# Where the list products of the next selection stand among the result products

**Profiler page.** How to read it: one execution, slowest core, us unless ns; L and a number is a source line. 1 busy time by engine, 2 the same in 40 slices (tenths; PEclk the granted TensorE clock), 3 DMA queues, 4 the chain that set the end, 5 groups by cost and what they waited for, 6 DMA issues and landing times.

```text
span 1721.5 us, 35963 instructions
## 1 busy us (share of the span) xinstructions
PE 1609.6 (94%) x12878; PEld 1477.2 (86%) x12878; DVE 1111.5 (65%) x2316; ACT 680.1 (40%) x1329; POOL 494.8 (29%) x489
## 2 busy tenths in 40 slices
PE   3989999999999999999999985898989898989998
PEld 1878888865999999999999974797979797979998
DVE  1554455546667676676767667968686868685741
ACT  1223332330566666676666600313231323232341
POOL 3111213300443434434344203031313131313152
PEclk7999999996999999999999996999998999999999
DMA  8886867772344444444444402020202020202220
GB/s 212 211 204 194 247 197 174 185 260 103 87 142 127 136 135 123 139 121 144 132 126 136 115 8 77 5 86 25 86 25 87 25 89 22 88 22 92 67 61 30
DMA packets 117265, 195.57 MB, mean 114 GB/s; under 512 B 15402, under 2 KB 93894, under 8 KB 113374
## 3 DMA queue, kind: packets, MB, share of 16 engines
q1 hardware_dynamic: 94990, 142.11, 27.0%
q0 software_dynamic: 22176, 52.08, 11.7%
HBM read 139.95 MB, written 54.19 MB: 113 GB/s over the span
## 4 chain that ended last, share of the span: by engine, by line
PE 76%; DVE 17%; DMA 3%; issue 2%; SPq 1%; ACT 0%; POOLq 0%; POOL 0%; DVEq 0%; ACTq 0%
PE ps L1261 16%; PE ps L1242 15%; PE ps L1338 11%; PE ps L1324 7%; PE ps L1094 6%; PE ps L1301 3%; DVE region_b L638 3%; PE ps L1280 2%; DVE hidden_low L1907 2%; PE ps L1079 2%; PE ps L1119 2%; PE ps L1062 2%; PE ps L1105 2%; PE ps L1216 2%; PE ps L1140 1%
## 5 line engine op out<-in xcount | busy, mean ns | idle before, releaser
L1016 POOL DMA_INDIRECT region_a<-rows_mixed,rows_of_tile_now x92 | 136.9, 1488 | 375.9 <-DVE rows_of_tile_now L1832 243.5
L1031 POOL DMA_INDIRECT region_b<-rows_after_moe,rows_of_expert x80 | 97.2, 1215 | 504.8 <-DVE rows_of_expert L740 482.9
L1261 PE MATMUL ps<-tile_w_high,tile_hidden_high 128*128 128x264 f32 x736 | 213.0, 289 | 0.0
L1242 PE MATMUL ps<-tile_x_high,tile_w_high 128*128 128x256 f32 x736 | 209.2, 284 | 2.1 <-issue 2.1
L1242 PE MATMUL ps<-tile_x_low,tile_w_high 128*128 128x256 f32 x736 | 209.2, 284 | 0.0
L1242 PE MATMUL ps<-tile_x_high,tile_w_low 128*128 128x256 f32 x736 | 209.1, 284 | 0.0
L1261 PE MATMUL ps<-tile_w_low,tile_hidden_high 128*128 128x264 f32 x736 | 209.1, 284 | 0.0
L1261 PE MATMUL ps<-tile_w_high,tile_hidden_low 128*128 128x264 f32 x736 | 208.9, 284 | 0.0
L1338 PE MATMUL ps<-expert_w_high,hidden_high 128*128 128x256 f32 (+1 forms) x640 | 192.8, 301 | 0.0
L1849 DVE TENSOR_TENSOR tile_w_low<-region_a,tile_w_high 128x1024 fp32r<-128x1024 f32 x92 | 113.9, 1239 | 119.0 <-ACT tile_w_high L1485 118.9
L1338 PE MATMUL ps<-expert_w_low,hidden_high 128*128 128x256 f32 (+1 forms) x640 | 186.4, 291 | 0.0
(11 more groups left out here) (251 smaller groups left out, 4012.6 us busy)
## 6 DMA issues: line engine op xcount, KB each, us to landing
region_a<-in_moe_w SPq DMA_DIRECT2D x46, 1024.0 KB, 5.3
region_c<-in_moe_w SPq DMA_DIRECT2D x16, 1024.0 KB, 6.3
rows_after_moe<-region_a SPq DMA_DIRECT2D x46, 260.0 KB, 2.6
region_b<-stage_out SPq DMA_DIRECT2D x80, 128.0 KB, 10.6
stage_out<-region_a POOLq DMA_DIRECT2D x80, 128.0 KB, 5.3
region_b<-in_moe_w SPq DMA_DIRECT2D x8, 1024.0 KB, 11.0
stage_out<-region_b SPq DMA_DIRECT2D x24, 320.0 KB
region_a<-stage_out SPq DMA_DIRECT2D x24, 320.0 KB
```

The lines of the kernel that those rows point to most:

```text
L1016: pool.indirect_dma_start(xs[:, s, :], None, rows1, bass.IndirectOffsetOnAxis(ap=idx_now[:, s:s + 1], axis=0), bounds_check=TP * GC, oob_i ...
L1031: pool.indirect_dma_start(xg[0:m, q, :], None, rows2, bass.IndirectOffsetOnAxis(ap=list_i[0:m, q:q + 1], axis=0), bounds_check=NT * P - 1, ...
L1242: last = pe.matmul(ps[:, 1 + f // 2, f % 2 * TR:(f % 2 + 1) * TR], w[:, k, f * P:(f + 1) * P], x[:, k, :], start=(n == 0), stop=(n == len( ...
L1261: last = pe.matmul(ps[:, 5 + s, 0:DG], h[:, f, s * P:(s + 1) * P], w[:, f, :], start=(f + n == 0), stop=(f == KF - 1 and n == 2))
```

**Timings so far.**

| | before |
|---|---|
| median of 3 runs | 1725.37 us (1723.83 to 1734.56) |
| profiled execution | 1723.26 us, span 1721.5 us |
| mean granted TensorE clock | 0.958 of full speed |
| TensorE busy | 94% of the span |
| VectorE busy | 65% |
| ScalarE busy | 40% |
| GpSimd busy | 29% |
| list products (L1301) | 736, last at 1640.7 us |
| chain that ended last, TensorE's share | 76% |
| of it, result products (L1338) | 11% |
| of it, list products (L1301) | 3% |

**Computes.**

```python
def _moe2_ref(x, w_gate, w1, w2):
    N, D = x.shape                    # 9984, 256
    E = w_gate.shape[1]               # 8; w1 is (8, 256, 1024), w2 is (8, 1024, 256)
    cap = N // E
    logits = x @ w_gate
    order = np.argsort(-logits.flatten())
    assigned = -np.ones(N, dtype=np.int64)
    counts = np.zeros(E, dtype=np.int64)
    for idx in order:
        tok, e = (int(idx) // E, int(idx) % E)
        if assigned[tok] >= 0 or counts[e] >= cap:
            continue
        assigned[tok] = e
        counts[e] += 1
        ...
    out = np.zeros((N, D), dtype=np.float32)
    for e in range(E):
        mask = assigned == e
        h = np.maximum(x[mask] @ w1[e], 0.0)
        out[mask] = h @ w2[e]
    return out
```

**Change tried.** A piece of list products can be issued in parts. The first part of a piece waits for the one-hot matrix, and the last one signals that the piece is summed. The pieces are cut into 20 groups (5, 5, 5, 5, 4 for a piece of 24, and 5, 5, 5, 5, 2 for one of 22). One group follows each block of three result products, from tile 3, block 2 (where the first piece stood before) to tile 5, block 5. Before, the four pieces followed the blocks (3, 2), (3, 6), (4, 3) and (5, 0).

```diff
-            def select_list_sum(s, g):
-                pe.wait_ge(s_oneh, s * LCH + g + 1)
+            def select_list_sum(s, g, at=0, many=LP):
                 lo, hi = LPIECES[g]
-                for c in range(lo, hi):
+                if at == 0:
+                    pe.wait_ge(s_oneh, s * LCH + g + 1)
+                for c in range(lo + at, min(lo + at + many, hi)):
                     last = pe.matmul(ps[:, 6, 64:64 + 2 * QT], row1h[:, g % 3, :, c - lo], lst[:, :, :, c],
                                      start=(c == 0), stop=(c == NT - 1))
-                last.then_inc(s_lstp, 1)
+                if lo + at + many >= hi:
+                    last.then_inc(s_lstp, 1)
...
-                    if hops and (q, f) in LISTS:
-                        select_list_sum(k + 1, LISTS.index((q, f)))
+                    if hops and 0 <= q * KF + f - LIST_FROM < len(LIST_STEPS):
+                        select_list_sum(k + 1, *LIST_STEPS[q * KF + f - LIST_FROM])
...
-            LISTS = [(3, 2), (3, 6), (4, 3), (5, 0)]
+            LIST_FROM = 3 * KF + 2
+            LIST_STEPS = [(g, at, 5) for g, (lo, hi) in enumerate(LPIECES) for at in range(0, hi - lo, 5)]
```

**Forecast.** The prediction took TensorE to bound the kernel where the change acts. Returns adding 8 us and clock drops giving back 11 us summed to about -3 us, so 1722 us, range 1714 to 1733 us.

**Outcome.** Change in run time: +0.61%.

| | before | after |
|---|---|---|
| median | 1724.08 us, 18 runs (1717.58 to 1734.56) | 1733.51 us, 18 runs (1722.78 to 1746.07) |
| profiled execution, span | 1721.5 us | 1734.3 us |
| mean granted TensorE clock | 0.958 | 0.961 |

The ratio is 1.0061, with a 95% interval of 1.0039 to 1.0084: the change made the kernel slower, by about 10 us. It was forecast to be about 3 us faster, at 1722 us. The mean clock rose a little, as hoped, and the time rose all the same.

A forecast was written before the change was run, and what follows sets the result against it.

The forecast's parts named there:

- The direction of the returns: TensorE, seven expert stages: 20 returns from list to result products instead of 4, 0.07 us each, unhidden, adding 8 us.
- The gain from the clock: TensorE, seven expert stages: clock drops cost 13 us; with five small products between full ones most go, 11 us back.
- TensorE's wait for VectorE's first one-hot piece: Start of each stage's first list products: the 0.91 us wait stays, since the first group begins at the same place.
- The later end of the list: List ends 1.8 us later; VectorE had 2.33 us to spare before splitting next tokens, so the stage's end stays.
- a way to a slower time, 1736 us: TensorE's list stretch: thin work for 14 us; returns cost 8 us, longer drops some 3 us; no separate chance given.
- the sum of two terms: Whole kernel: 8 us for returns minus 11 us from the clock, about -3 us, giving 1722 us.

**Why the prediction was wrong.**

The main cause of the slower time is the number of returns from list products (20 columns) to result products (256 columns) on TensorE. Each costs 0.11 us, and the change makes 20 of them in each of seven expert stages where there were 4. The part of a stage that the change touches went from 22.84 to 24.66 us where the clock took nothing, 12.7 us for seven stages. Moved three blocks of result products later in both kernels, so that TensorE waits in neither, the groups of five cost 1.8 us a stage more than the bursts of 22 and 24, with the granted clock at 1.00 through all seven stages of both. That isolates it. The clock gave back only 4.4 us of the 12.7, and 8.3 us were left in the profiled pair; the medians differ by 9.4.

**The direction of the returns was right, their price was too low.** The prediction counted 112 more returns and took 0.07 us for each, from one block of fifteen result products behind a burst (1.87 us against 15 x 0.12), so 8 us in all. Two things were left out. A block of three in the changed kernel takes 0.45 us against 0.36, so the return itself is 0.08 to 0.09; the 0.07 was the small difference of two rounded lengths of nearly 2 us, and it was multiplied by 112. And a group of five list products takes 0.37 us and not 0.35. The sum is 0.11 us, and the missing 0.04 on 112 returns is worth about the 4.7 us between 8 and 12.7.

**Why a return costs anything** is argued, and not shown by a run of its own. The Trainium skill, in "TensorE: Matmul & The Clock Gate", in the part on what happens when a matmul is issued, says that the load of the next weights is pulled ahead and runs while the present matmul streams, and under "LDWEIGHTS" gives it a time by its columns, 128 / 1.2, an estimate of 107 ns by that page. The loads recorded here last longer and overlap one another: 0.23 us for the first result product behind a group, 0.19 for the others. By the page's picture a list product of 20 columns, which takes 0.07 us, would leave too little streaming to hide that load. The trace is in keeping with it, but does not prove it: the load starts 0.07 us ahead of its product where the others start 0.11 to 0.12 ahead, and the first result product takes 0.20 us to hand over where the others take 0.12. A change of data type from bf16 to f32 is not needed for it. In the kernel before, the first result product behind two short f32 products takes as long, 0.21 us to the next start:

```profile
1378.99 0.28 PE L1295 MATMUL ps<-region_c,before 128*128 128x2 f32 x2
1379.13 0.37 PE L1338 MATMUL ps<-expert_w_high,hidden_high 128*128 128x256 f32 x1
1379.34 0.28 PE L1338 MATMUL ps<-expert_w_low,hidden_high 128*128 128x256 f32 x1
```

**The gain from the clock was right in kind and too large.** The prediction read that the clock fell in six of seven stages before, for 13 us (12.5 by the whole stages), and expected the groups to give back 11 of it. In the profiled execution they removed all falls but one. What was not seen is how long that one lasts. The forecast counted falls and took it that each costs what it did before, 1 to 3 us; the one that stayed cost 8.1 us, since the clock went to 0.50 two microseconds into the groups and stayed there for 24 us, until the groups were over. So 4.4 us came back in place of 11. With the list products moved three blocks earlier and the wait ahead of them doubled to 2.0 us, the clock fell in six of seven stages with the groups of five, for 6.6 to 8.1 us each; with the bursts it fell in all seven, for 1.1 to 4.1 each. The wait and the list products are the same in both, so it is the form of the work that decides how long the clock stays down: a burst is followed by twelve or fifteen result products, a group by three.

**How many such falls there are changes from run to run,** which would also account for the wider scatter. The 18 runs after stand in three clumps by their mean clock: 3 at 0.970 to 0.971 with 1722.8 to 1725.4 us, 9 at 0.961 to 0.965 with 1729.5 to 1736.1, and 6 at 0.955 to 0.957 with 1739.5 to 1746.1. A fall of 24 us to half takes 0.5 x 24 / 1734 = 0.007 from the mean, about the step between the clumps. That reads as none, one and two falls, about 1.2 on average. It is inferred from the mean clocks and one profiled execution, and the times fit it only in part: the middle of the clumps goes up by 8 us, the cost of one such fall, and then by 13. If it holds, the three runs without a fall say most: at 1722.8 to 1725.4 us they only draw level with the 1724.08 of before, since the returns cost 12.7 us and all the falls before were worth 12.5. Even a clock that never fell would not have made this change pay.

**What held.** TensorE's wait for VectorE's first one-hot piece stayed, as forecast (0.92 us after, 0.91 before). The later end of the list did no harm: VectorE's time to spare before it splits the next tokens shrank from 2.33 to 0.55 us, by the 1.8 us that were forecast, and the stretch from the transposes to the next stage's one-hot piece is the same. The prediction also named a way to a slower time, 1736 us: thin work for 14 us brings the clock down for longer while the returns cost 8 us. In the profiled execution that happened in one stage of seven, and the clock as a whole still gave time back.

**The step that failed** is the sum of two terms, +8 us for the returns and -11 us for the clock. In the profiled pair they measured +12.7 and -4.4. The first was mis-sized, 0.07 us a return where it is 0.11. The second took it that a fall that stays costs no more than before, where it cost 8.1 us. Both were off in the same direction, and the sign of the sum turned.

**What would have won.** The wait was what brought most falls about in the kernel before. With the bursts left whole and begun three blocks of result products later, the wait and the falls of all seven stages are gone, and the kernel takes 1702.37 us against 1725.78, a ratio of 0.987.

**What to carry to other kernels.**

Count the switches between short and long products before the products are interleaved, and read the price of one from many rows: a few hundredths of a microsecond times a hundred switches decide a change of this size. When the clock falls behind a wait, take the wait away first; with the short products spread evenly the clock may fall less often, but once down it may stay down until they are over, here for 24 us. A cost per event is not fixed when the change alters what follows the event.

**What was not expected of the hardware.**

The list products don't follow the clock: five take 0.37 us at a granted clock of 1.0 and 0.34 at 0.5, while three result products go from 0.45 to 0.83 us.

A fall doesn't need a wait. With up to ten list products to each three result products TensorE was never idle in the stretch, and the clock still went to 0.50 in every stage, in the first one some 4 us in. The Trainium skill, in "TensorE: Matmul & The Clock Gate", under "A second HAM failure mode", tells of a kernel whose clock went up and down because the engine was idle for very short times, often, between groups of matmuls. The falls here behind a wait of 0.91 us show as well that a short idle time can stand ahead of a fall, though there was one such wait in a stage and not many; the falls with groups of ten came with the engine counted as busy throughout.

Nor does the same wait always bring one: with a wait of 2.0 us ahead of the groups of five, one stage in seven kept the full clock.
